# Turning the rows of the last stage in 64-token halves instead of 128-token tiles

**Trace summary.** The page is one execution under the profiler, slowest core; times in us unless marked ns, Lnnn a source line. Parts: engine busy times, 40 slices in busy tenths (PEclk is TensorE's granted clock), DMA queues, the critical chain, the costliest instruction groups (busy, mean ns, idle before and its releaser), DMA issues.

```text
span 906.6 us, 12938 instructions
## 1 busy us (share of the span) xinstructions
PE 887.6 (98%) x4416; PEld 762.9 (84%) x4416; DVE 375.9 (41%) x731; ACT 283.1 (31%) x585; POOL 371.0 (41%) x371
## 2 busy tenths in 40 slices
PE   4999999999999999999999999999999999999998
PEld 3999999999888888888888888888888888788886
DVE  4988898889412121212121211212121213755563
ACT  3888888888311111111010101011111111223222
POOL 4487655663572046602066401167220397411110
PEclk9999999999999999999999999999999999999999
DMA  8666668753340002100012100012100021000001
GB/s 242 170 186 165 186 182 214 196 131 90 91 186 0 0 23 93 70 0 0 0 46 93 46 0 0 0 69 80 36 0 0 0 84 55 12 24 23 12 23 47
DMA packets 25641, 65.22 MB, mean 72 GB/s; under 512 B 5536, under 2 KB 7712, under 8 KB 25480
## 3 DMA queue, kind: packets, MB, share of 16 engines
q1 hardware_dynamic: 23304, 59.12, 22.3%
q10 hardware_dynamic: 2304, 5.70, 2.5%
HBM read 36.80 MB, written 3.31 MB: 44 GB/s over the span
## 4 chain that ended last, share of the span: by engine, by line
PE 95%; DVE 2%; issue 2%; ACT 1%; POOL 1%; SPq 0%; DMA 0%; DVEq 0%; ACTq 0%; POOLq 0%
PE bank L1060 10%; PE bank L1073 10%; PE bank L1062 10%; PE bank L1075 10%; PE bank L1061 10%; PE bank L1074 10%; PE bank L1018 8%; PE bank L995 7%; PE bank L1006 7%; PE bank L1121 2%; PE bank L1123 2%; PE bank L1122 2%; PE bank L979 2%; PE bank L1093 2%; PE bank L1095 2%; PE bank L1094 2%
## 5 line engine op out<-in xcount | busy, mean ns | idle before, releaser
L892 DVE SCALAR_TENSOR_TENSOR g_lo<-bank,g_hi 128x512 fp32r<-128x512 f32 x96 | 66.4, 691 | 344.3 <-ACT g_hi L732 344.3
L732 ACT ACTIVATE g_hi<-bank 128x512 fp32r<-128x512 f32 x96 | 57.4, 598 | 456.9 <-PE bank L1062 456.9
L564 POOL TENSOR_TENSOR y_acc<-y_acc,y_part 128x512 f32<-128x512 f32 x48 | 60.9, 1306 | 270.0 <-DVE y_part L898 270.0
L829 DVE TENSOR_TENSOR pt_lo<-bank,pt_hi 128x384 fp32r<-128x384 f32 x192 | 97.3, 549 | 2.3 <-ACT pt_hi L668 2.3
L822 DVE TENSOR_SCALAR_CACHE_REDUCE masked<-bank 128x768 f32<-128x768 f32 x96 | 91.6, 956 | 15.2 <-PE bank L995 8.8
L659 ACT ACTIVATE prob<-masked,row_min 128x768 f32<-128x768 f32 x96 | 90.1, 939 | 9.4 <-issue 5.4
L668 ACT ACTIVATE pt_hi<-bank 128x384 fp32r<-128x384 f32 x192 | 84.1, 491 | 27.4 <-PE bank L1006 27.4
L1006 PE MATMUL bank<-ident,prob 128*128 128x128 f32 x576 | 79.3, 272 | 1.3 <-DVE pt_lo L829 1.1
L1060 PE MATMUL bank<-x_hi,wa_hi 128*128 x192 | 74.8, 390 | 0.0
L1062 PE MATMUL bank<-x_hi,wa_lo 128*128 x192 | 74.7, 389 | 0.0
L1073 PE MATMUL bank<-g_hi,wa_hi 128*128 128x512 f32 x192 | 74.7, 389 | 0.0
(11 more groups left out here) (137 smaller groups left out, 1675.1 us busy)
## 6 DMA issues: line engine op xcount, KB each, us to landing
w_raw<-weights_in SPq DMA_DIRECT2D x40, 512.0 KB, 3.3
q_hihi<-q_hi SPq DMA_DIRECT2D x30, 192.0 KB, 4.3
k_raw<-k_t SPq DMA_DIRECT2D x8, 384.0 KB, 5.3
v_raw<-v_in SPq DMA_DIRECT2D x8, 384.0 KB, 5.0
k_himask<-k_hi SPq DMA_DIRECT2D x16, 192.0 KB, 4.7
k_hilo<-k_hi SPq DMA_DIRECT2D x16, 192.0 KB, 4.7
k_hilo<-k_lo SPq DMA_DIRECT2D x16, 192.0 KB, 4.9
rec_wide<-rec_rows SPq DMA_DIRECT2D x16, 192.0 KB, 3.3
```

Source lines behind the costliest of these rows:

```text
L829: dve.tensor_tensor(pt_lo[:, m % PT, :], turned(m), f32(pt_hi[:, m % PT, :]), ALU.subtract).then_inc(pt_lo_done, 1)
```

**Timings so far.**

- device time, 3 runs: 909.55 us (909.25 to 909.84)
- the profiled execution: 908.57 us, span 906.6 us
- granted TensorE clock: 1.0 of full speed in every slice
- TensorE busy: 887.6 us, 98% of the span
- VectorE / ScalarE / GpSimd busy: 375.9 / 283.1 / 371.0 us (41% / 31% / 41%)
- share of TensorE in the chain that ended last: 95%
- transposes of the last stage (L1109): 96, median 273 ns of one, first at 775.3 us, last at 892.1 us
- TensorE busy from 785 to 884 us: 11.00 of every 11.00 us

**Task.**

```python
def _moe2_ref(x, w_in, w_out, g_ln):            # x 1536x512, w_in 512x1024, w_out 1024x512
    h = x @ w_in
    h_max = np.max(h, axis=-1, keepdims=True)
    e = np.exp(h - h_max)
    sm = e / (np.sum(e, axis=-1, keepdims=True) + 1e-09)
    solu = h * sm
    mu = np.mean(solu, axis=-1, keepdims=True)
    var = np.mean((solu - mu) ** 2, axis=-1, keepdims=True)
    ln = (solu - mu) / np.sqrt(var + 1e-06) * g_ln
    return (ln @ w_out).astype(np.float32)
```

**Change tried.** Each transpose of 128 tokens by 128 features becomes two of 64 tokens by 128 features. The first reads partitions 0 to 63 of `z` and writes the first of the two banks, the second reads partitions 64 to 127 and writes the second bank, so that a bank now holds 64 tokens of all 8 feature blocks, and no longer 128 tokens of 4 of them. The copies by ScalarE and VectorE read a bank and write their 64 columns of each block, so that `nt_hi` and `nt_lo` are laid out as before. `project` needs both banks before its first matmul and waits for both there. The hardware loop of TensorE over the first eight steps becomes eight steps written out; the loops of the other engines stay.

```diff
+        def turned_half(t, c):
+            return bank[:, turned_bank(t) + c, :].rearrange("p (f n) -> p f n", f=FB)
+
+        def token_half(nt, c):
+            return nt[:].rearrange("p a (f n) -> p (a f) n", f=FB // 2)[:, :, c * D:(c + 1) * D]
...
                 for c in range(2):
-                    act.activation(nt_hi[r][:, c, :], bank[:, turned_bank(t) + c, :], ACT.Copy).then_inc(nt_hi_done, 1)
+                    act.activation(token_half(nt_hi[r], c), turned_half(t, c), ACT.Copy).then_inc(nt_hi_done, 1)
...
-                    dve.tensor_tensor(nt_lo[r][:, c, :], bank[:, turned_bank(t) + c, :], f32(nt_hi[r][:, c, :]),
+                    dve.tensor_tensor(token_half(nt_lo[r], c), turned_half(t, c), f32(token_half(nt_hi[r], c)),
                                       ALU.subtract).then_inc(nt_lo_done, 1)
...
                 for f in range(FB):
-                    mm = pe.transpose(bank[:, turned_bank(t) + f // 4, (f % 4) * P:(f % 4 + 1) * P],
-                                      z_of(t, r)[:, f * P:(f + 1) * P], ident[:])
+                    for part in range(2):
+                        rows = own_half(part)
+                        mm = pe.transpose(bank[:, turned_bank(t) + part, f * D:(f + 1) * D],
+                                          z_of(t, r)[rows, f * P:(f + 1) * P], ident[rows, rows])
                 mm.then_inc(nt_full, 1)
 
             def project(t, r):
                 pe.wait_ge(o_copied, t + 1)
+                pe.wait_ge(nt_lo_done, 1 + 2 * t + 2)
                 for f in range(FB):
-                    if f % 4 == 0:
-                        pe.wait_ge(nt_lo_done, 1 + 2 * t + f // 4 + 1)
...
-            with pe.Fori(0, TT // 2 - 2) as j:
-                for r in range(2):
-                    step(2 * j + r, r)
+            for t in range(TT - 4):
+                step(t, t % 2)
```

**Estimate beforehand.** The prediction took TensorE to bound the last stage, without a gap until the last few tiles. It summed -2.2 us from ten turns and +0.64 us of later wait to about -1.5 us: 908.0 us, range 904.8 to 913.5.

**Effect.** Change in run time: +0.21%.

The change made the kernel a little slower: 911.50 us, the median of 20 runs (909.69 to 913.26), beside 909.74 us before (20 runs, 908.13 to 910.47). The ratio is 1.0021, with a 95% interval of 1.0015 to 1.0027, so about 1.9 us more. The profiled execution took 910.0 us.

A forecast was written before the change was run, and what follows sets the result against it.

The forecast's parts named there:

- the late wait: Last stage, near the end: the projection waits for both low halves, not the first, and starts about 0.64 us later.
- The saving of a turn: Last stage, TensorE: a pair costs three quarters of the transpose it replaces, 0.22 us a turn, 2.2 us over ten.
- the whole 0.87 us that a turn costs the stream: TensorE, last stage: 0.79 us from a turn's first start to the next matmul, which takes 0.31 us, not 0.23.
- the halves overlap: TensorE's turns: one half's weight load overlaps the other half's work; without overlap, 5.2 us more over twelve turns, 915.4 us.
- a stretch of `hidden` matmuls: Last stage, everywhere but the end: a whole stretch of hidden matmuls hides the projection's later wait of about 0.64 us.

**Why the forecast of a gain was wrong.**

**The main cause.** The kernel became 1.9 us slower because the projection (the multiplication by `w_out`) needs both turned banks at once, and at two of the twelve tiles nothing covers the time until the second is ready. Splitting by tokens puts 64 tokens of every feature block in each bank, so that a projection waits for the second low half, which VectorE makes from the second bank, where the first had been enough. This puts the projection 0.60 us later behind VectorE's work for the tenth tile, where TensorE's wait grew from 0.98 to 1.97 us, and 0.69 us later for the first, where it grew from 0.46 to 1.13 us; the rest of the growth is only that the split turns end sooner. In a traced execution at full clock the last stage, counted from the last matmul ahead of the first turn to the end, took 132.25 us where it was 131.51, 0.74 us more. In another, at 911.82 us, the granted clock fell to half for about 3.5 us right behind the longer wait at the tenth tile, which took 1.6 us more. With whole transposes in the tenth tile alone the kernel came back to 1.0007 of before (0.9998 to 1.0016), with whole ones in the first as well to 0.9993 (0.9984 to 1.0002); the late wait put into the kernel before, with nothing else of the change, cost 1.0010 (1.0001 to 1.0019), about half of the loss. The other half goes with the tenth tile and, as far as the two traces of the change tell, with the fall of the clock there.

**The saving of a turn was over-sized.** The forecast took 0.22 us a turn, 2.2 us over ten, from a guess that a pair of halves costs three quarters of a whole. That ratio was close: 16 halves take 0.64 us where 8 whole transposes took 0.79, 0.81 of it. What failed was to charge it against the whole 0.87 us that a turn costs the stream, entry and exit included. They got dearer: the matmul ahead of the turn lasts to the next start for 0.32 us instead of 0.23, the one behind for 0.34 instead of 0.31. A step became 0.03 us shorter, not 0.22, and ten split turns with no late wait made the last stage 0.50 us shorter in all (131.01 against 131.51 us), not 2.2. The late wait with no split turn made it 1.08 us longer (132.59 us). So already at full clock the gain is smaller than the loss.

The weight loads show the entry: ahead of a whole turn the first load starts with the last full matmul, ahead of a split one 0.31 us after that (801.81 against 801.50 us), and no weights are loaded for 0.35 us.

**That the halves overlap was right.** The forecast had the two halves of a pair overlap on the two halves of the array's rows. Sent in an order in which neighbours lie on the same rows of the array, the same sixteen halves took 0.95 us a turn instead of 0.64. The Trainium skill, TensorE: Matmul & The Clock Gate, section "Part 3: Packing small matmuls — row/col tiling", says that tiles on different groups of rows run at the same time; the trace agrees, with 40 ns a half against 59. Its figures there, 3.07 times for four tiles, are for longer matmuls; here two tiles gave 1.5 times, and against the whole transpose only 1.2 times.

**The late wait was seen at one place and missed at the other.** The forecast counted 0.64 us for it at the end (0.60 measured) and said that a stretch of `hidden` matmuls (those by `w_in`) covers it elsewhere, since TensorE works without a gap until the last few tiles. The span read for that, 785 to 884 us, begins behind the first tile's wait. For the first tile the stretch doesn't cover it: VectorE normalises the second tile before it makes the first tile's low halves, so in the kernel before they start only at 782.25 us, after TensorE's last `hidden` matmul there has started (782.14 us), and the projection waits for the first of them already. The list of TensorE's waits before the change showed it: two waits for low parts, not one. With the tenth tile whole, making the first whole too took 0.57 us off the last stage.

**A fall of the clock had no place in the sum.** The forecast priced a longer wait at its length. In the one traced execution where the clock fell behind it, that cost 1.6 us on top. Thirteen of the 20 runs of the change take 911.1 us or more, the other seven 910.35 or less; if the thirteen are those with the fall, 0.74 us in all runs and 1.6 us in thirteen of 20 come to 1.8 us, an estimate near the 1.9 measured. Only one such run has a trace, and the mean clock of a run doesn't tell them apart exactly: 0.998 also comes from a fall 14 to 20 us into the program, seen in traces whose last stage ran at full clock.

**What stays open** is what decides whether the clock falls. A wait of 1.97 us stands in a trace with no fall, one of 1.96 us in a trace with one; whole transposes and 2.19 us had none in their trace, and one run of seven with a mean clock under 0.998. With whole transposes and 1.59 us no run of 11 lies under 0.998; with the split halves sent one row half after the other and 1.56 us two of five do, at 0.996. That points to the split turns ahead of the wait taking part, but no run settles it.

**What to carry to other kernels.**

Before a producer's output is cut along another axis, look at what the consumer needs first: a cut along the axis it can start on lets it begin after half, a cut across it makes it wait for all, and that shows at the first and last tiles, where too little is left to overlap. Smaller instructions that overlap are worth what the stream shows from the matmul before them to the matmul behind them, not what they take among themselves. And a wait of TensorE of about two microseconds may, as in one trace here, be followed by a fall of the clock that costs nearly as much again, so a median well above what one trace explains calls for a second trace.

**What the runs showed of the hardware.**

- Whole float32 transposes of 128x128 cost 99 ns each in the stream (0.79 us for 8), though one is shown with 273 ns; halves of 64 tokens cost 40 ns each when they alternate between the two halves of the array's rows, and 59 ns when they don't. Two halves in a row on the same rows are thus dearer than one whole (118 against 99 ns).
- Going from matmuls on all rows to transposes on half of them took 0.09 us more than going to whole transposes, in each of the turns read and whatever the order of the halves.
- TensorE's granted clock fell to 0.50 of full speed, 1.2 of 2.4 GHz, about 0.6 us after a wait of 1.96 us ended (887.54 to about 888.2 us), while it was busy without a gap, and was full again some 3.5 us later. The same kernel with 1.97 us of waiting stayed at full clock in another execution.
